# Attention, two dense products and routed experts on one core: the second half of an attention stage moves among the row tiles

**Profiler page.** How to read it: one execution, slowest core, us unless ns; L and a number is a source line. 1 busy time by engine, 2 the same in 40 slices (tenths; PEclk the granted TensorE clock), 3 DMA queues, 4 the chain that set the end, 5 groups by cost and what they waited for, 6 DMA issues and landing times.

```text
span 694.7 us, 14660 instructions
## 1 busy us (share of the span) xinstructions
PE 687.8 (99%) x5043; PEld 629.0 (91%) x5044; DVE 367.9 (53%) x696; ACT 268.7 (39%) x653; POOL 105.5 (15%) x173
## 2 busy tenths in 40 slices
PE   9999999999999999999999999999999999999997
PEld 7899999999999999999999998888888888888885
DVE  5598565355265546436535488554465635652121
ACT  5556432334143232324321255263554535542121
POOL 7010001000000100000010002222221222221211
PEclk9999999999999999999999999999999999999999
DMA  8963111302403130240125054844456554411110
GB/s 330 349 245 110 49 43 73 130 27 73 145 1 100 35 112 27 73 146 1 47 96 192 16 183 141 279 160 159 158 183 232 182 166 161 151 36 45 33 45 31
DMA packets 29917, 82.76 MB, mean 119 GB/s; under 512 B 3565, under 2 KB 3693, under 8 KB 29872
## 3 DMA queue, kind: packets, MB, share of 16 engines
q1 hardware_dynamic: 24544, 66.13, 27.6%
q0 software_dynamic: 5040, 15.47, 6.3%
q10 hardware_dynamic: 288, 0.52, 0.2%
HBM read 72.68 MB, written 10.49 MB: 120 GB/s over the span
## 4 chain that ended last, share of the span: by engine, by line
PE 97%; DMA 2%; ACT 1%; DVE 0%; issue 0%; POOLq 0%; ACTq 0%
PE bank L489 29%; PE bank L491 28%; PE bank L490 28%; PE bank L797 3%; PE bank L625 3%; PE bank L593 3%; PE bank L775 1%; PE bank L609 1%; DMA w3r<-in_w3T 1%; DMA wo<-in_w_out 1%; PE bank L757 1%; PE bank L499 0%; ACT prob L856 0%; PE bank L541 0%; PE bank L529 0%; PE bank L535 0%
## 5 line engine op out<-in xcount | busy, mean ns | idle before, releaser
L489 PE MATMUL bank<-Wh,abh 128*128 128x272 f32 (+1 forms) x288 | 83.5, 290 | 0.0
L491 PE MATMUL bank<-Wh,abl 128*128 128x272 f32 (+1 forms) x288 | 82.0, 285 | 0.0
L1169 DVE TENSOR_TENSOR wbuf<-raw,wbuf 128x1024 f32 (+1 forms) x64 | 75.3, 1221 | 12.6 <-ACT wbuf L928 12.4
L490 PE MATMUL bank<-Wl,abh 128*128 128x272 f32 (+1 forms) x288 | 81.8, 284 | 0.0
L1363 DVE TENSOR_TENSOR hTl<-bank,hTh 128x512 fp32r<-128x512 f32 x44 | 28.4, 686 | 97.5 <-ACT hTh L978 97.5
L1182 DVE TENSOR_TENSOR ab_f<-bank,a_sb 128x384 f32<-128x384 f32 x48 | 26.8, 557 | 89.9 <-PE bank L491 89.3
L489 PE MATMUL bank<-wbuf,hTh 128*128 (+1 forms) x176 | 70.7, 402 | 0.1
L489 PE MATMUL bank<-wbuf,xsTh 128*128 (+1 forms) x176 | 70.4, 400 | 0.0
L491 PE MATMUL bank<-wbuf,hTl 128*128 (+1 forms) x176 | 68.8, 391 | 0.0
L490 PE MATMUL bank<-wbuf,xsTh 128*128 (+1 forms) x176 | 68.6, 390 | 0.0
L491 PE MATMUL bank<-wbuf,xsTl 128*128 (+1 forms) x176 | 68.6, 390 | 0.0
(11 more groups left out here) (208 smaller groups left out, 1437.3 us busy)
## 6 DMA issues: line engine op xcount, KB each, us to landing
raw<-in_expert_w SPq DMA_DIRECT2D x64, 512.0 KB, 4.4
qk<-in_qk SPq DMA_DIRECT2D x24, 448.0 KB, 4.9
vv<-in_v SPq DMA_DIRECT2D x24, 384.0 KB, 4.4
x_rows<-x_sb POOLq DMA_DIRECT2D x18, 256.0 KB, 2.3
w3r<-in_w3T SPq DMA_DIRECT2D x5, 512.0 KB, 5.4
woT<-in_w_outT SPq DMA_DIRECT2D x4, 512.0 KB, 8.9
w1r<-in_w SPq DMA_DIRECT2D x4, 512.0 KB, 6.5
w2r<-in_w SPq DMA_DIRECT2D x4, 512.0 KB, 7.3
```

Source lines behind the costliest of these rows:

```text
L489: pe.matmul(dst, lh, rh, start=first, stop=False)
L490: pe.matmul(dst, lh, rl, start=False, stop=False)
L491: return pe.matmul(dst, ll, rh, start=False, stop=last)
L1169: dve.tensor_tensor(wbuf[:, bass.ds(wcol(e, part, 1, c * PC), PC)], raw[part * NP1 + c][:, :], f32(wbuf[:, bass.ds(wcol(e, part, 0, c * PC ...
```

**Starting point.**

| what | value |
|---|---|
| median of three runs | 695.93 us |
| profiled execution | 696.81 us, span 694.7 us |
| TensorE matmuls, busy | 687.8 us (99%) |
| VectorE, ScalarE, GpSimd busy | 367.9 (53%), 268.7 (39%), 105.5 us (15%) |
| chain that ended last | 97% TensorE, 2% DMA, 1% ScalarE |
| TensorE's waits for others, whole span | 1.5 us, 0.3 us and 0.2 us, none at the attention's lines |
| small products in all | score L593 576, value L625 576, turn L609 72 |

**Computes.**

```python
def _attn_ref(q, k, v):                       # 4 batches, 8 heads, 576 positions, head_dim 64
    scores = scale * np.matmul(q, k.transpose(0, 1, 3, 2))
    mask = (rel >= 0) & (rel < 64)            # rel = query position - key position
    scores = np.where(mask, scores, -1000000000.0)
    attn = softmax over keys
    return np.matmul(attn, v)

def reference(...):
    x = attention output as (2304, 512)
    x = ((x @ w1) * (x @ w2) @ w3) @ w_out    # 512 -> 1024 -> 1024 -> 512
    # then each token goes to one of 8 experts, relu(x @ w1[e]) @ w2[e], scaled by two gates
    return _moe2_ref(x, ...)
```

**Patch.** It acts on stages b = 1 to 5, that is, inside chunks 0 to 4. Stage 0, which runs during the folding of W, keeps its order. Counted in groups of small products that stand between dense products, a stage was: turn 0 | turn 1 and score 2 | values 0 and 1 and score 3 | turn 2 | turn 3 | values 2 and 3 and the next stage's scores 0 and 1. It becomes: turn 0 | turn 1 | values 0 and 1 and scores 2 and 3 | turn 2 | turn 3 | values 2 and 3 and the next scores. The third group now stands inside row tile 0, behind its fifth f; turns 2 and 3 stand inside row tiles 3 and 4, and the last group inside row tile 5, all behind the fifth f (the last group stood behind the third). The values of blocks 0 and 1 go into the two dense banks that hidden tile 7 has left and that row tiles 2 and 3 take next, with waits on both sides. VectorE's and ScalarE's parts for blocks 2 and 3 move with them.

```diff
@@ -268,30 +268,30 @@
             return key_start(3 * j + i) - key_start(3 * j)
 
         head_of_row = lambda G: PLACES[G][2] == 0
-        score_bank = lambda b, p, h: bank[(4 if b > 0 and p == 1 else 5) + 2 * h]
+        score_bank = lambda b, p, h: bank[(4 if b > 0 and p % 2 else 5) + 2 * h]
         turn_bank = lambda b, p: bank[6 if b > 0 and p % 2 else 4]
-        value_bank = lambda b, p: row_bank(b - 1, p) if b > 0 and p >= 2 else bank[4 if b > 0 and p % 2 else 6]
+        value_bank = lambda b, p: row_bank(b - 1, 2 + p % 2) if b > 0 else bank[6]
         buf_of = lambda p, h: p % 2 * 2 + h
         stats = lambda p: slice(p % 2 * 6, p % 2 * 6 + 6)
 
 
         def scored(b, e):
-            return ({4: (2,), 6: (3,)} if b > 0 else {0: (0,), 1: (1,), 4: (2,), 7: (3,)}).get(e, ())
+            return ({} if b > 0 else {0: (0,), 1: (1,), 4: (2,), 7: (3,)}).get(e, ())
 
         def laid(b, e):
-            return ({0: (0,), 1: (1,), 5: (2,), 7: (3,)} if b > 0 else {0: (0,), 2: (1,), 5: (2,), 8: (3,)}).get(e, ())
+            return ({0: (0,), 1: (1,), 8: (3,)} if b > 0 else {0: (0,), 2: (1,), 5: (2,), 8: (3,)}).get(e, ())
 
         def raised(b, e):
-            return ({1: (0,), 2: (1,), 6: (2,), 8: (3,)} if b > 0 else {1: (0,), 3: (1,), 6: (2,), 9: (3,)}).get(e, ())
+            return ({1: (0,), 2: (1,), 8: (2,), 9: (3,)} if b > 0 else {1: (0,), 3: (1,), 6: (2,), 9: (3,)}).get(e, ())
 
         def weighed(b, e):
-            return ({2: (0,), 3: (1,), 7: (2,), 9: (3,)} if b > 0 else {2: (0,), 4: (1,), 7: (2,), 10: (3,)}).get(e, ())
+            return ({2: (0,), 3: (1,), 9: (2,), 10: (3,)} if b > 0 else {2: (0,), 4: (1,), 7: (2,), 10: (3,)}).get(e, ())
 
         def turned(b, e):
-            return ({3: (0,), 4: (1,), 9: (2,), 11: (3,)} if b > 0 else {4: (0,), 7: (1,), 9: (2,), 11: (3,)}).get(e, ())
+            return ({3: (0,), 5: (1,)} if b > 0 else {4: (0,), 7: (1,), 9: (2,), 11: (3,)}).get(e, ())
 
         def valued(b, e):
-            return ({6: (0, 1)} if b > 0 else {7: (0,), 9: (1,), 11: (2,)}).get(e, ())
+            return ({} if b > 0 else {7: (0,), 9: (1,), 11: (2,)}).get(e, ())
 
         def last_valued(b):
             return (2, 3) if b > 0 else (3,)
@@ -584,7 +584,7 @@
                 if b == 0 and G > 0:
                     pe.wait_ge(masked, 2 * G)
                 if b > 0 and p != 1:
-                    pe.wait_ge(masked, 2 * (b * NP + (0, 0, 1, 3)[p]))
+                    pe.wait_ge(masked, 2 * (b * NP + (0, 0, 1, 2)[p]))
                 for i in range(3):
                     for h in range(2):
                         rows = slice(h * D, (h + 1) * D)
@@ -603,7 +603,7 @@
                 if b > 0 and p < 2:
                     pe.wait_ge(masked, 2 * (b * NP + 2))
                 if b > 0 and p >= 2:
-                    pe.wait_ge(o_lo, b * NP + 2)
+                    pe.wait_ge(masked, 2 * (b * NP + 4))
                 pe.wait_ge(p_ok, G + 1)
                 for i in range(3):
                     mm = pe.transpose(turn_bank(b, p)[:, i * P:(i + 1) * P], prob[p % 2][:, i * P:(i + 1) * P], ident[:, :])
@@ -688,6 +688,8 @@
                         pe.wait_ge(ab_ok, cc * KF + (KF - 1))
                     if i >= 4:
                         pe.wait_ge(xB_ok, cc * CT + (i - 2))
+                    if b is not None and i in (2, 3):
+                        pe.wait_ge(o_lo, b * NP + (i - 1))
                     first, end = PARTS[n]
                     for f in range(KF):
                         if i == 0:
@@ -696,16 +698,26 @@
                         ws = slice(f * WXC + first, f * WXC + end)
                         mm = product3(row_bank(cc, i)[:, 0:end - first], abh[:, ts], abl[:, ts], Wh[:, ws], Wl[:, ws],
                                       f == 0, f == KF - 1)
-                        if between and f == 2:
+                        if between and f == 4:
                             between()
                     mm.then_inc((xA_done, xB_done)[n], 1)
 
-                def values_then_scores():
-                    for p in last_valued(b):
-                        value(b, p)
+                def first_values():
+                    pe.wait_ge(a_ok, b * KF)
+                    pe.wait_ge(ab_ok, b * KF)
+                    value(b, 0)
+                    value(b, 1)
+                    score(b, 2)
+                    score(b, 3)
+
+                def last_values():
+                    value(b, 2)
+                    value(b, 3)
                     if b + 1 < STAGES:
                         score(b + 1, 0)
                         score(b + 1, 1)
+
+                within = {} if b is None else {0: first_values, 3: lambda: turn(b, 2), 4: lambda: turn(b, 3), 5: last_values}
 
                 if cc == 0:
                     score(b, 0)
@@ -719,12 +731,7 @@
                     if final and f == 4:
                         early_ids()
                 for n, tt, i in row_tiles:
-                    if b is not None and KF + i == NSTEP - 1:
-                        row_tile(i, n, tt, values_then_scores)
-                    else:
-                        row_tile(i, n, tt)
-                        if b is not None:
-                            attend(b, KF + i)
+                    row_tile(i, n, tt, within.get(i))
                     if final and i == 1:
                         x_transposes(0, bank[7])
                     if final and i == CT:
@@ -958,8 +965,8 @@
                             if (part, p) == (1, 1):
                                 xs_out(0, bank[7])
                 for n, tt, i in row_tiles:
-                    if b is not None and KF + i == NSTEP - 1:
-                        for p in last_valued(b):
+                    if b is not None and i in (0, NSTEP - KF - 1):
+                        for p in (0, 1) if i == 0 else (2, 3):
                             value_hi(b, p)
                     row_tile(i, n, tt)
                     attend(KF + i)
@@ -1209,9 +1216,14 @@
                             split_lo(0, (2 * tt + 1) // NP1, (2 * tt + 1) % NP1)
                         else:
                             xs_out(0, bank[7])
-                    if b is not None and KF + i == NSTEP - 1:
-                        for p in last_valued(b):
+                    if b is not None and i in (0, NSTEP - KF - 1):
+                        for p in (0, 1) if i == 0 else (2, 3):
                             value_lo(b, p)
+                    if b is not None and i == 0:
+                        masks(b, 2)
+                    if b is not None and i in (3, 4):
+                        turn_out(b, i - 1, 0)
+                        turn_out(b, i - 1, 1)
                     row_tile(i, n, tt)
                     if b is not None:
                         attend(b, KF + i)
```

**Outcome.** The edit hardly moved the run time (-0.25%).

The changed kernel has a median of 694.63 us (694.34 to 695.02) against 696.24 us (695.79 to 697.44) for the kernel before in the same set of runs: ratio 0.9975, 95% interval 0.9969 to 0.9982, that is 1.7 us off with an interval of 1.3 to 2.2 us (the two medians lie 1.6 us apart). Against this larger set the kernel before stands 0.3 us higher than in the three runs shown ahead of the prediction.

The account below looks back on a forecast made before the run. The prediction took TensorE to bound the kernel where the change acts: 0.99 us saved less 0.65 us added, net 0.34 us a stage, over five stages 1.7 us off, giving 694.2 us, range 693.4 to 695.5 us.

Parts of the forecast that it names:

- TensorE sets the end, so only its own products and new waits count: Changed chunks: TensorE, 97% of the chain that ended last, waits for nobody; only small products' company and new waits matter.
- The sum, 0.99 us off and 0.65 us back: Each stage: taking the score from the turn's group saves 0.99 us; joining a group with a score adds 0.65 us.
- the 0.34 us: Net saving claimed per stage from moving one score; over five stages 1.7 us off, all on the path.
- The number of groups: Groups of small products per stage: claimed to stay at six, as the number of products stays too.
- The turns cost the same between tiles or inside one: Turns moved inside row tiles: claimed to cost the same as between tiles; a turn alone takes 0.25 us.
- No new wait: Tightest hand-over, VectorE's output of turn 3 to values 2 and 3: 0.35 us to spare; others estimated 1 us and more.
- Two more of its estimates: Values in row tile 0 some 1.9 us after hidden tile 7, bank emptied about 0.8; low parts some 4 us early.
- the margin of blocks 2 and 3 at their turns: Turns 2 and 3 in their new places: blocks 2 and 3 claimed to reach them with 1.5 us left.

**Why the prediction was right.**

**The main cause.** The change made the kernel 1.7 us faster (ratio 0.9975, 0.9969 to 0.9982) because TensorE goes into the 64 by 64 weights of the scores, and out of them, once less a stage. A score between a turn and a dense product costs 0.99 us; behind another score it costs 0.65 us. Five stages make 1.7 us. With that one score of each stage put back behind the turn, and all the rest of the change kept, the kernel took 696.33 us against 696.13 for the kernel before in the same set of runs, a ratio of 1.0002: the whole gain was gone.

**TensorE sets the end, so only its own products and new waits count.** Right. It has 98% of the chain after the change and waits for nobody in the changed stretch.

**The sum, 0.99 us off and 0.65 us back.** Right in its terms: the turn that lost its score went from 1.24 to 0.25 us, and the group that received it from 2.36 to 3.02 us. The prediction's 1.7 us is what the ratio gives, and the changed stretch is 1.76 us shorter in the trace. The forecast time, 694.2 us, lies 0.4 us under the measured 694.63, mostly because it was counted from a median of three runs, 695.93 us, and the kernel before took 696.24 us in fifteen.

**Where the 0.34 us comes from was not said.** The prediction took the price from the lengths of groups and gave no cause. With the same products, in the same group and place, but in the order value, score, value, score, the group took 3.33 us instead of 3.02 and the kernel 696.10 us instead of 694.63. So what costs is the change between products of unlike weight shapes, 0.31 us for two. The two changes that the real change saved are of the same size: into a score from a turn 0.17 us (the score starts 0.42 us behind the turn, a dense product 0.25), and out of it to a dense product 0.17 us. A turn and a score are alike in data type and in the width of the moving operand, so neither of these is needed to explain the cost. The Trainium skill, TensorEngine Tiling (Array Packing), section Key Properties, says that changing the tiling mode drains TensorE. The trace agrees in where the time goes, if each weight shape is taken for a mode of its own, which no row says: 0.31 us go at 128x64 to 64x64 and back, and behind a dense product a score starts 0.10 us late (0.27 instead of 0.17 us), while a turn, whose weights are 128x128 like those of the dense products, starts on time. What happens inside the engine no row shows.

**The number of groups doesn't matter much.** It stayed six in the change. With the score as a seventh group, alone between two hidden tiles, the kernel took 696.55 us, and the score cost 1.03 us against 1.01 behind the turn.

**The turns cost the same between tiles or inside one.** Right: 0.25 us to the next dense product in either place.

**The place itself brings nothing that can be measured.** The second half now stands among the row tiles, with more time for VectorE and ScalarE; with all of that kept and the one score put back, the ratio to before was 1.0002 (0.9994 to 1.0011). By the plan of the banks, which no run varied, the place is what makes the merger possible: two scores take four banks, 4 to 7, so the two values need others, and hidden tile 7 has just left two that row tiles 2 and 3 want only later.

**No new wait.** Right at the tightest point. The prediction gave VectorE's output of the last turn 0.35 us to spare. It was ready 2.81 us after the transposes began, at 239.60. The last dense product before the values began at 239.85, so another dense product could have followed at about 239.97: 0.37 us to spare. The values started at 240.05, 0.20 us behind the last dense product, and the 0.21 us in the same place of the kernel before show that this is no new wait. Two more of its estimates held: the first values came 1.2 us after the bank of hidden tile 7 was emptied (estimate 1.1), and their low parts were ready 4.5 us before row tile 2 (estimate some 4).

**The step that missed, without consequence:** the margin of blocks 2 and 3 at their turns, estimated as 1.5 us, was about twice that. GpSimd, which prepares a turn's input, was done at 230.74 and 233.77, and the turns came at 233.62 and 236.79, 2.9 and 3.0 us later. The profile of after, timeline of GpSimd:

```profile
229.91 0.83 POOL L1499 TENSOR_TENSOR prob<-prob,rec 128x384 f32<-128x384 f32 x1 [24.55 <-DVE rec L1085]
232.94 0.83 POOL L1499 TENSOR_TENSOR prob<-prob,rec 128x384 f32<-128x384 f32 x1 [2.19 <-DVE rec L1085]
```

**What to carry to other kernels.**

On an engine that is busy 99% of the time, the order of its own products is still worth something: let products of one weight shape stand together, and count how often the engine goes from one shape to another. Here each such change between two small groups, or from a small group to the dense products, cost 0.15 to 0.17 us. Read it from the distance between the first start of a group and the first start behind it, once for the group alone and once in company, and multiply by the number of stages. If banks are what keeps the like products apart, look for the point in the schedule where other tiles have just left theirs.

**What the runs showed of the hardware that was not expected.**

The cost of leaving one of the small shapes comes out nearly the same whatever follows. 48 score records take 1.47 us and 24 take 0.82, so 24 more take 0.65 and leaving the scores for dense products costs 0.17 us. Leaving them for values takes the same: in the interleaved order 24 score records run from 223.44 to 224.25, 0.81 us. A value of 24 records followed by a score takes 0.85 us and one of 48 takes 1.55, so 24 more take 0.70 and leaving the values costs about 0.15 us. From a turn to a score it is 0.42 us where a turn and a dense product have 0.25, again 0.17 us. Leaving the dense products is cheaper: a lone score starts 0.27 us behind a dense product of 384 columns and a turn 0.17 us, and values start 0.22 us behind one of 272 columns instead of 0.126, so it is 0.10 us.

Beside that, the first dense product after any small group starts 0.20 to 0.29 us ahead of the next one instead of 0.12 to 0.17, also behind a turn, which has the weight shape of the dense products (0.26 us from 211.13 on in the kernel after). No run here tells whether this is the data type (the profile shows the dense operands written as fp32r and a turn's as f32) or something else.
